# Gate-scan preparation moved from VectorE to GpSimd in an mLSTM and two-MoE kernel

### What does this kernel compute?

```python
# q, k, v, o_gate: (4, 8, 768, 40); i_gate, f_gate: (4, 8, 768)
for t in range(S):
    m_new = np.maximum(f_gate[:, :, t] + m, i_gate[:, :, t])
    f_stab = np.exp(f_gate[:, :, t] + m - m_new)
    i_stab = np.exp(i_gate[:, :, t] - m_new)
    m = m_new
    C = f_stab[:, :, None, None] * C + i_stab[:, :, None, None] * np.einsum('bhd,bhe->bhde', vt, kt)
    n = f_stab[:, :, None] * n + i_stab[:, :, None] * kt
    h_tilde = np.einsum('bhde,bhe->bhd', C, qt)
    nq = np.einsum('bhd,bhd->bh', n, qt)[:, :, None]
    denom = np.maximum(np.abs(nq), 1.0)
    y[:, :, t] = o * h_tilde / denom          # o = sigmoid(o_gate[:, :, t])
x = _moe_ref(x=y_as_tokens, w_gate, w1, w2)   # 8 experts, 320 -> 1024 -> 320
return _moe2_ref(x=x, phi, w1, w2)            # 8 experts x 4 slots
```

### What was edited?

The three elementwise sums over REST that precede the second scan, and the two that follow it (the sources), go from VectorE to GpSimd. VectorE keeps the scan and waits for GpSimd ahead of it. On GpSimd this work comes before the first mask; the second copies of the exponent sides and the zero pads now follow the first mask, and the first column of ones follows the pads. `value_ones(1)` moves into the loop. ScalarE waits for two counts of `g_rest`.

```diff
--- before.py
+++ after.py
@@ -480,12 +480,34 @@
 
             pool.wait_ge(masks_ready, 1)
             exponent_sides(0)
+            pool.wait_ge(g_scan, 1)
+            ch.step(g.tensor_tensor(gg[:, REST], gf[:, REST], gm[:, REST], ALU.add))
+            g.tensor_tensor(gg[:, REST], gg[:, REST], after(REST), ALU.subtract).then_inc(g_rest, 1)
+            ch.step(g.tensor_tensor(gi[:, REST], gi[:, REST], after(REST), ALU.subtract))
+            pool.wait_ge(g_scan, 3)
+            ch.step(g.tensor_tensor(gi[:, REST], gi[:, REST], gG[:, REST], ALU.subtract))
+            g.tensor_tensor(gr.rearrange("p (c t) -> p c t", c=C), gi.rearrange("p (c t) -> p c t", c=C),
+                            G_end.broadcast_to([BH, C, P]), ALU.add).then_inc(g_rest, 1)
+
             def mask_decays(i):
 
                 pool.wait_ge(dec_raw, i + 1)
                 d = dec[i % 2]
                 g.affine_select(out=d, in_=d, compare_op=ALU.is_ge, fill=0.0, base=0,
                                 pattern=[[0, 2], [0, NP], [1, P]], channel_multiplier=-1).then_inc(dec_ready, 1)
+
+            mask_decays(0)
+            pool.wait_ge(dec_ready, 1)
+            exponent_sides(1)
+            for n in range(B):
+                g.memset(blocks[n], 0.0).then_inc(pads_ready, 1)
+            for n in range(3):
+                ch.step(g.memset(xs[n][:, DM:DP], 0.0))
+            ch.step(g.memset(yc[:, DM:DP], 0.0))
+            ch.step(g.memset(wg[:, :, E:32], 0.0))
+            ch.step(g.memset(wg[KD[2][1]:P, 2, 0:E], 0.0))
+            ch.step(g.memset(ph[KD[2][1]:P, 2, :], 0.0))
+            pool.sem_inc(pads_ready, 1)
 
             def value_ones(i):
 
@@ -548,26 +570,12 @@
                 if z == PARTS[part_][1]:
                     low.then_inc(w_split[part_], 1)
 
-            pool.wait_ge(g_scan, 2)
             value_ones(0)
-            value_ones(1)
-            mask_decays(0)
-            pool.wait_ge(dec_ready, 1)
-            exponent_sides(1)
             mask_decays(1)
-            for n in range(B):
-                g.memset(blocks[n], 0.0).then_inc(pads_ready, 1)
-            for n in range(3):
-                ch.step(g.memset(xs[n][:, DM:DP], 0.0))
-            ch.step(g.memset(yc[:, DM:DP], 0.0))
-            ch.step(g.memset(wg[:, :, E:32], 0.0))
-            ch.step(g.memset(wg[KD[2][1]:P, 2, 0:E], 0.0))
-            ch.step(g.memset(ph[KD[2][1]:P, 2, :], 0.0))
-            pool.sem_inc(pads_ready, 1)
             pool.wait_ge(g_ready, 1)
             for i in range(NT + 2):
                 c, b = ORDER[min(i, NT - 1)]
-                if 1 < i < NT:
+                if 0 < i < NT:
                     value_ones(i)
                 if i < STATES:
                     state_values(i)
@@ -728,7 +736,7 @@
             high_parts(FIRST)
             decays(0)
             decays(1)
-            act.wait_ge(g_rest, 1)
+            act.wait_ge(g_rest, 2)
             s.activation(gr, gr, ACT.Exp).then_inc(g_exp, 1)
             s.activation(gf, gG, ACT.Exp).then_inc(g_exp, 1)
             high_parts(REST)
@@ -881,20 +889,8 @@
                              head_of[0:HD, :].unsqueeze(2).broadcast_to([HD, H, P]), ALU.mult)
             v_.tensor_tensor(exp_cols[0][HD:P], split_gates[HD:P, FIRST].unsqueeze(1).broadcast_to([HD, B, P]),
                              batch_of[HD:P, :].unsqueeze(2).broadcast_to([HD, B, P]), ALU.mult).then_inc(exp_first, 1)
-            def rest_of_scans():
-
-                ch.step(v_.tensor_tensor(gg[:, REST], gf[:, REST], gm[:, REST], ALU.add))
-                ch.step(v_.tensor_tensor(gg[:, REST], gg[:, REST], after(REST), ALU.subtract))
-                v_.tensor_tensor(gi[:, REST], gi[:, REST], after(REST), ALU.subtract)
-                ch.step(v_.tensor_tensor_scan(gG[:, REST], gr[:, REST], gg[:, REST], 0.0, ALU.mult, ALU.add))
-
-            def rest_of_sources():
-
-                ch.step(v_.tensor_tensor(gi[:, REST], gi[:, REST], gG[:, REST], ALU.subtract))
-                v_.tensor_tensor(gr.rearrange("p (c t) -> p c t", c=C), gi.rearrange("p (c t) -> p c t", c=C),
-                                 G_end.broadcast_to([BH, C, P]), ALU.add).then_inc(g_rest, 1)
-
-            rest_of_scans()
+            dve.wait_ge(g_rest, 1)
+            v_.tensor_tensor_scan(gG[:, REST], gr[:, REST], gg[:, REST], 0.0, ALU.mult, ALU.add).then_inc(g_scan, 1)
 
             def rest_of_gates():
 
@@ -965,8 +961,6 @@
                     gate_reciprocal(i - 2)
                 if i < NT:
                     weigh(i)
-                if i == 0:
-                    rest_of_sources()
                 if 1 <= i <= NT:
                     numerators(i - 1)
                     denominators(i - 1)
```

### What does the profiler show before the change?

One profiled execution on the slowest core, in us unless ns is written; L12 is line 12 of the kernel. 1 busy time (PEld: TensorE's weight loads), 2 busy tenths in 40 slices (PEclk: granted clock), 3 DMA queues, 4 the chain that ended last, 5 costly groups with the idle time before them and its releaser, 6 DMA issues.

```text
span 575.5 us, 11396 instructions
## 1 busy us (share of the span) xinstructions
PE 515.5 (90%) x3845; PEld 435.7 (76%) x3846; DVE 325.4 (57%) x553; ACT 195.3 (34%) x428; POOL 329.3 (57%) x301
## 2 busy tenths in 40 slices
PE   6899999999882589999999999999999999979583
PEld 4788888888771569898988989898989898952222
DVE  7657786786865736336478575754663333351113
ACT  2534554646822222323232332323242323220003
POOL 4585877878772157539996959491696342002000
PEclk9558999999975579999999999999999999988897
DMA  7057897989600043372514142420501840049947
GB/s 216 0 177 237 282 276 225 316 246 282 196 35 11 17 121 93 109 217 95 174 61 155 80 139 96 130 105 11 201 17 34 280 132 5 3 127 355 299 165 273
DMA packets 30240, 86.23 MB, mean 150 GB/s; under 512 B 4720, under 2 KB 15072, under 8 KB 28160
## 3 DMA queue, kind: packets, MB, share of 16 engines
q1 hardware_dynamic: 23408, 75.07, 40.8%
q0 software_dynamic: 2480, 5.59, 3.7%
q10 hardware_dynamic: 4320, 5.15, 2.6%
HBM read 72.67 MB, written 8.37 MB: 141 GB/s over the span
## 4 chain that ended last, share of the span: by engine, by line
PE 62%; DVE 15%; POOL 9%; issue 8%; DMA 3%; ACT 1%; SPq 0%; DVEq 0%; POOLq 0%; ACTq 0%
PE bank L1385 7%; PE bank L1387 6%; PE bank L1386 6%; PE bank L1368 6%; PE bank L1369 5%; PE bank L1370 5%; PE bank L1396 4%; PE bank L1260 4%; PE bank L1410 3%; PE bank L1243 3%; DVE ys L924 3%; DVE gates L1085 2%; PE bank L1514 2%; PE bank L1372 2%; POOL hb L526 2%
## 5 line engine op out<-in xcount | busy, mean ns | idle before, releaser
L1385 PE MATMUL bank<-W_high,h_high 128*128 x248 | 79.1, 319 | 1.7 <-DVE h_low L1110 1.6
L639 POOL TENSOR_TENSOR W_high<-W,ones 128x3072 fp32r<-128x3072 f32 (+1 forms) x12 | 58.6, 4886 | 36.9 <-PE bank L1387 36.9
L1387 PE MATMUL bank<-W_low,h_high 128*128 x248 | 76.4, 308 | 0.0
L1386 PE MATMUL bank<-W_high,h_low 128*128 x248 | 76.3, 308 | 0.0
L796 ACT ACTIVATE h_high<-bank 128x512 fp32r<-128x512 f32 x62 | 33.7, 595 | 123.7 <-PE bank L1396 119.5
L605 POOL TENSOR_TENSOR W_low<-W,W_high 128x3072 fp32r<-128x3072 f32 (+1 forms) x12 | 74.9, 6240 | 0.9
L915 DVE RECIPROCAL hb<-hb 128x320 f32<-128x320 f32 x24 | 51.7, 2153 | 28.4 <-POOL hb L526 28.4
L648 POOL DMA_INDIRECT combine_slots<-gates,back_i x31 | 29.8, 961 | 60.3 <-ACT gates L784 36.0
L1066 DVE TENSOR_TENSOR yc<-bank,slot_gate 128x320 f32<-128x320 f32 x31 | 15.2, 492 | 75.7 <-PE bank L1387 75.7
L1368 PE MATMUL bank<-W_high,x_high 128*128 x124 | 52.5, 424 | 5.0 <-DVE x_high L1093 2.5
L1243 PE MATMUL bank<-ys 128*128 128x82 f32 (+1 forms) x384 | 52.8, 298 | 0.0
(11 more groups left out here) (252 smaller groups left out, 1094.9 us busy)
## 6 DMA issues: line engine op xcount, KB each, us to landing
ys<-in_kvo_rows_dram SPq DMA_DIRECT2D x24, 484.0 KB, 5.2
ys<-in_qk_columns_dram SPq DMA_DIRECT2D x24, 448.0 KB, 4.5
W<-in_moe_w_rows_dram SPq DMA_DIRECT2D x8, 1280.0 KB, 9.1
W<-in_moe_w_main_dram SPq DMA_DIRECT2D x8, 1024.0 KB, 5.6
W<-in_moe_w_rows_dram SPq DMA_DIRECT2D x10, 640.0 KB, 9.5
W<-in_moe_w_main_dram SPq DMA_DIRECT2D x10, 512.0 KB, 5.7
xs<-ys ACTq DMA_DIRECT2D x29, 160.0 KB, 2.1
W<-in_moe_w_rest_dram SPq DMA_DIRECT2D x16, 256.0 KB, 6.3
```

The source lines that it names most:

```text
L639: g.tensor_tensor(W_high[:, columns(e % 2, part_)], w, ones[:, 0:1].broadcast_to(list(w.shape)), ALU.mult).then_inc(high_ready, 1)
L1385: mm(dst, h_high[:, kk, :], high, start=(kk == 0), stop=False)
L1386: mm(dst, h_low[:, kk, :], high, start=False, stop=False)
L1387: last = mm(dst, h_high[:, kk, :], w2_at(W_low, slot, kk), start=False, stop=(kk == NF - 1))
```

### How long did it take before?

| what | value |
|---|---|
| median of 3 runs | 577.63 us (575.76 to 578.69) |
| the profiled execution's own time | 577.63 us |
| its span in the trace | 575.5 us |
| TensorE busy | 515.5 us, 90% |
| VectorE busy | 325.4 us, 57% |
| GpSimd busy | 329.3 us, 57% |
| ScalarE busy | 195.3 us, 34% |
| granted TensorE clock, 0 to 10 us | 1.00 |
| granted TensorE clock, 15 to 45 us | 0.50 |
| granted TensorE clock, 50 to 140 us | 1.00 |

### What happened to the run time?

Slower: a run takes 1.3% more time than it did.

The changed kernel took 583.41 us (median of 4 runs, 581.17 to 586.14), against 576.69 us (573.03 to 578.69, 4 runs) for the kernel before on the same chip. The ratio is 1.0133 with a 95% interval of 1.009 to 1.0175: it became slower, by 6.7 us in the medians. The profiled execution took 588.12 us with a span of 586.4 us.

What follows compares the result with a forecast made beforehand. The start, up to the first weighted scores, was taken as the bound: 1.1 + 0.9 + 2 to 3.7, less 0.3 at most, about 5 us slower. Forecast 582.5 us, range 578.5 to 587.

Steps and rivals of the forecast that it cites:

- removing the sums from VectorE frees almost nothing: VectorE, beside TensorE's scores and outputs: removing three early sums and two sources frees at most 0.3 us.
- GpSimd's sums hold up VectorE's first chunk by 2 to 3.7 us: VectorE's first gate chunk: three early GpSimd sums, from about 6.5 us, delay the first exponents by 2 to 3.7 us.
- the mask comes later behind the scan and the sources: GpSimd's first mask: ready at 17.4 us even without contention, against first weighting at 16.34; 1.1 us in the sum.
- the first outputs wait 0.9 us more for the column of ones: First outputs: first value column set only after the pads, 4.3 us of GpSimd work behind the mask; another 0.9 us.
- TensorE's clock could rise earlier in the work and turn the result: Half clock, about 13 to 46 us: rises some tiles earlier, GpSimd's sums slip between VectorE's; 574 us, chance of faster 0.07.

### Why was the prediction right: a held-up first chunk, and a mask behind it?

The prediction was 582.5 us, slower; the kernel took 583.41 us against 576.69. The main cause is that work moved off VectorE went ahead of, and into, the chain that releases the first tile. That chain is: gates on VectorE, exponents on TensorE, their exponential on ScalarE, the mask on GpSimd, the weighting of TensorE's scores by it on VectorE, the outputs on TensorE. The first outputs started at 24.88 us instead of 19.78, 5.1 us late, and the first transposes of finished rows 5.07 us late. With all five sums back on VectorE the time was that of the kernel before on the same chip, 579.26 against 578.88 us (ratio 0.9991, 0.9949 to 1.0034).

**That removing the sums from VectorE frees almost nothing** was right. They cost it 5.1 us, beside TensorE's scores and outputs. In the changed kernel VectorE stood idle for 4.38 us ahead of the first weighting.

**That GpSimd's sums hold up VectorE's first chunk by 2 to 3.7 us** was right: the first exponents came 3.2 us late. Two sums of 128 columns took 1.59 and 1.22 us instead of 0.28, each ending just after a sum of GpSimd. With GpSimd filling memory for 5.1 us instead, the same operations took 0.28 us and the exponents started at 11.01 us. The Trainium skill, SBUF — State Buffer, section Who interferes with whom, states that a VectorE instruction with two inputs in SBUF contends with a GpSimd instruction that reads SBUF, and not with one that only writes. The changed kernel and the one with the fills agree with it.

**That the mask comes later behind the scan and the sources** was right, with two terms mis-sized. The scan was taken at 2.38 us, which is what it needs beside GpSimd's mask and copy; alone it took 1.48. The sources were put at 1.3 and 1.5 us and took 1.53 and 1.47. By the measured durations an undisturbed chunk would have given a mask at about 16.9 us (11.1, then 1.48, 1.53, 1.47 and 1.09, and 0.2 of gaps) instead of 17.4. Added to the 3.2 us this is 20.1 us; the mask ended at 20.06. The Trainium skill, GPSIMD Engine Reference, section Performance versus the Vector engine, gives a ratio of 1.96 for a sum of 2,048 columns on GpSimd and on VectorE; here, with 640 columns, GpSimd took 1.31 to 1.53 us and VectorE 0.81, a ratio of 1.6 to 1.9.

**What the prediction did not see** is that there were two chains of the same length. The held-up chunk also delays TensorE's scores, which ended at 20.03 us, 0.03 us ahead of the mask; 0.5 us of their 3.8 us of delay is the half clock of the first exponents, so the tie is in part chance. So neither part could be taken out alone. With only the three early sums back on VectorE, the chunk was on time, but those sums again stood ahead of the scan, and the first weighting came at 19.29 instead of 20.17 us; the kernel took 583.35 us against 578.88 for the kernel before on that chip. With only the two sources back, the mask was ready at 17.65 us, but the scores were late and the weighting came at 19.87; it took 582.96 us against the same 578.88. With both it came at 15.84. That the mask alone is enough was seen from the other side: with every sum on VectorE and the mask held until 20.88 us by fills, the kernel took 585.3 us against 576.44.

**That the first outputs wait 0.9 us more for the column of ones** was right, at 1.19 us: the pads and copies between the first mask and the ones took 4.55 us, put at 4.3. With only the ones set earlier the wait was gone and the outputs started at 23.55 us. The time of that kernel, 586.27 us in 4 runs against 578.88, did not show it.

**Luck in the sum.** With the measured 3.2 us the predicted terms give 1.1 + 0.9 + 3.2, so 5.2 us; by the measured durations the mask's share is about 0.6, the ones' 1.3, and the start was 5.1 us late. Two errors of 0.4 to 0.5 us nearly cancel. And the whole lost 6.7 us in the medians where 4.9 was forecast over 577.63; that 583.41 lies so near 582.5 owes something to the lower 576.69 of the kernel before in the measured comparison.

**That TensorE's clock could rise earlier in the work and turn the result** did not happen. These are the stretches of the kernel before and of the changed kernel (the first field after the busy times is the granted clock, then the share of the DMA engines and GB/s):

```profile
30.00:46.00 16.00, 16.00 (x103) 14.24 (x103) 8.92 (x13) 5.66 (x14) 12.55 (x28) 0.50 0.61 197
46.00:60.00 14.00, 14.00 (x148) 12.07 (x147) 10.93 (x14) 8.55 (x20) 9.84 (x14) 0.95 0.82 249
```

```profile
30.00:46.00 16.00, 13.82 (x91) 11.62 (x92) 9.42 (x13) 5.41 (x12) 12.46 (x27) 0.50 0.39 108
46.00:60.00 14.00, 14.00 (x89) 12.40 (x88) 6.86 (x12) 4.12 (x10) 7.50 (x14) 0.50 0.52 185
```

From 46 to 60 us TensorE is busy throughout in both, but it issued 148 matmuls at a mean clock of 0.95 (2.4 GHz for nearly all of it) in the one and 89 at 0.50 (1.2 GHz) in the other. That cost the changed kernel 3.8 us: the transposes of the first three finished tiles start at 45.03, 50.69 and 56.20 us in the kernel before and at 50.10, 58.55 and 65.03 in the changed one, 5.1 us late at first and 8.8 at the third. It is one part of the 10.9 us between the two profiles, and the clock later works both ways. The lateness of the changed kernel was 5.1 us at the first outputs, 7.1 at the last (176.3 against 169.2 us), 7.6 at the start of the experts, 8.7 at their end and 10.9 at the end of the program. In the last tiles it was the kernel before that had the lower clock (0.88 from 140.0 to 169.2 us, against 1.00 from 146.0 to 176.3 in the changed kernel), and behind the experts the changed one (0.83 against 0.87).

How much of the 6.7 us is clock is not settled. Among runs whose mean granted clock lies between 0.915 and 0.918, the kernel before took 577.24 to 579.35 us (6 runs, over all chips) and the changed kernel 581.71 to 583.69 (8 runs), with medians 4.4 us apart; this is near the 5.1 us of the start. The traces point to the late start for the rest: in the three whose first outputs started by 20.5 us the clock was back at full at 32 to 47 us, in the five whose outputs started at 23.3 us or later at 51 to 60, and the mean granted clock of their kernels was on average 0.917 to 0.923 in the first group and 0.908 to 0.915 in the second. With one trace of each kernel, and the clock of one kernel moving as far between its own runs, this is not shown to be cause and effect.

### What carries over to other kernels?

Idle or lighter engines are worth something only if the moved work is off the chain there too: before moving elementwise work to GpSimd, look at what VectorE does at the same moment, and at what stands behind it in GpSimd's queue. A short VectorE operation whose time jumps to the end of a GpSimd instruction is a wait, although the profile calls it busy. And when two chains end at the same point within a tenth of a microsecond, undo both parts before judging either.

### What did the runs show of the hardware?

A VectorE scan is held up like a sum: 640 columns took 1.48 us alone and 2.38 us beside GpSimd's mask and copy; 128 columns took 0.41 alone and 1.37 to 1.61 beside GpSimd's sums. VectorE got one short operation done for each sum of GpSimd, so three sums of 1.31 to 1.53 us held the chunk up by 3.2 us. The hold-up goes both ways: GpSimd's first mask took 1.09 us alone and 1.53 beside VectorE's sum and scan, its copy of 1,024 columns 1.03 alone and 2.11 beside the scan.

The point where TensorE's clock returns to full after its half-speed stretch moved by more than the start of the work: about 47 us in the kernel before, 60 in the changed one, 59 with the early sums back, 51 with the sources back, 59 with the ones early, 53 with only the mask late, 40 with GpSimd filling, and about 32 us, with a second half-speed stretch from 49 to 56, with all sums back. I had expected 46 to 50 for the last. Of two runs of the kernel before on one chip, one had a mean granted clock of 0.906 and took 581.78 us, the other 0.927 and 575.53 us.
